# One tensor of chunk slots for four weight matrices, and attention by 64-row and 64-column TensorE tiles

### Which function is being tuned?

```python
# attention: q, k, v are (4, 8, 576, 64); factor = 4
q_d = q.reshape(B, H, S // 4, 4, D).mean(axis=3)   # k_d, v_d alike
out_d = softmax(q_d @ k_d.T / sqrt(D)) @ v_d
out_up = np.repeat(out_d, 4, axis=2)
mask = np.abs(pos[:, None] - pos[None, :]) < 4
out_local = softmax(where(mask, q @ k.T / sqrt(D), -1e9)) @ v
x = (out_up + out_local) laid out as (2304, 512)
# layer 1: w_in (512, 2048), w_out (2048, 512)
h = x @ w_in1
x = (h * (1.0 / (1.0 + np.exp(-h)))) @ w_out1
# layer 2: the same shapes
h = x @ w_in2
out = np.where(h > 0.0, h, np.exp(np.minimum(h, 0.0)) - 1.0) @ w_out2
```

### Which lines change?

The four regions become one tensor of 33 slots of 1024 words. The halves of a chunk lie together in its slot, and a matrix is staged one slot behind (or in other slots free at the time), so that each can be loaded earlier; every chunk has its own load semaphore. The scan of the second matrix goes to ScalarE, as a sum of absolute values in place of a maximum; those of the third and fourth, and their scaling and splitting, are spread over tiles of layer 1. The block-diagonal keys and their zeroing go; each attention matmul (transposes aside) becomes two, one for each head, on 64 of the array's rows (scores, with each head in a PSUM bank of its own) or 64 of its columns (values). The values of both heads then come out on their own partitions, so that one VectorE operation takes them. Hidden and output products of layer 1 share two PSUM banks. TensorE's and VectorE's wait for the constants at the start goes; keep-warm matmuls are 3 instead of 2 at a place.

```diff
-        WORDS = KC * FF
-        WCH = 8
-        region = [sb(f"region{i}", [P, WORDS]) for i in range(4)]
+        CW = 1024
+        WCH = KC * FF // CW
+        FG = FC // WCH
+        slots = sb("slots", [P, (4 * WCH + 1) * CW])
+        FINAL = [0, WCH, 2 * WCH, 3 * WCH]
+        STAGE = [2 * WCH + 1, WCH + 1, 2 * WCH + 1, 3 * WCH + 1]
+        overlay = slots[:, CW * STAGE[3]:]
+        layer2 = slots[:, CW * FINAL[1]:CW * FINAL[2]]
...
+        def stage(i, c):
+
+            return slots[:, CW * (STAGE[i] + c):CW * (STAGE[i] + c + 1)]
+
+        def half(i, h, c):
+
+            n = 2 * CW * (FINAL[i] + c) + CW * h
+            return slots[:, :].bitcast(F16)[:, n:n + CW]
+
+        def final(i):
+            return slots[:, CW * FINAL[i]:CW * (FINAL[i] + WCH)].bitcast(F16)
...
-        h_bank1, y_bank1 = [0, 1], [2, 3]
-        s_bank, pt_bank, o_bank = [4, 5], 6, 7
+        h_bank1, y_bank1 = [0, 1], [0, 1]
+        s_bank, pt_bank, o_bank = [2, 4], 6, 7
         total = psum[:, o_bank, BANK - 1:BANK]
-        w_bank = [psum[:, b, :] for b in (y_bank1[0], y_bank1[0], o_bank, o_bank)]
+        w_bank = [psum[:, b, :] for b in (h_bank1[1], o_bank, o_bank, o_bank)]
...
-                pe.matmul(bank[0:SPH, 0:2 * SP], q_pool[:, par, SPH * i:SPH * i + SPH],
-                          k_pool[:, par].rearrange("p a b -> p (a b)"),
-                          start=True, stop=True).then_inc(scored, 1)
+                for h in range(2):
+                    mm = pe.matmul(bank[0:SPH, h, 0:SP], q_pool[head(h), par, SPH * i:SPH * i + SPH],
+                                   k_pool[head(h), par, :], start=True, stop=True)
+                mm.then_inc(scored, 1)
...
-                mm = pe.matmul(bank[0:QB, 2 * KW * k:2 * KW * (k + 1)], q_sb[:, par, q0:q0 + QB],
-                               k_bd[:, par, :, q0:q0 + KW], start=True, stop=True)
+                for h in range(2):
+                    mm = pe.matmul(bank[0:QB, h, KW * k:KW * (k + 1)], q_sb[head(h), par, q0:q0 + QB],
+                                   k_sb[head(h), par, q0:q0 + KW], start=True, stop=True)
...
-                    mm = pe.matmul(dst[:, 0:2 * SPH], v_pool[0:SPH, par, kh, :],
-                                   prob_t[0:SPH, s % 2, 2 * SPH * kh:2 * SPH * (kh + 1)],
-                                   start=(kh == 0), stop=(kh == 1))
+                    for h in range(2):
+                        c = SPH * (2 * kh + h)
+                        mm = pe.matmul(dst[head(h), 0:SPH], v_pool[0:SPH, par, kh, head(h)],
+                                       prob_t[0:SPH, s % 2, c:c + SPH], start=(kh == 0), stop=(kh == 1))
             else:
                 for k in range(2):
-                    mm = pe.matmul(dst[:, 2 * QB * k:2 * QB * (k + 1)],
-                                   v_loc[0:KW, par, 2 * (i - DSTEPS) + k, :],
-                                   prob_t[0:KW, s % 2, 2 * QB * k:2 * QB * (k + 1)],
-                                   start=True, stop=True)
+                    for h in range(2):
+                        c = QB * (2 * h + k)
+                        mm = pe.matmul(dst[head(h), QB * k:QB * (k + 1)],
+                                       v_loc[0:KW, par, 2 * (i - DSTEPS) + k, head(h)],
+                                       prob_t[0:KW, s % 2, c:c + QB], start=True, stop=True)
...
-            for h in range(2):
-                r = slice(HD * h, HD * h + HD)
-                last = dve.tensor_reduce(
-                    k_pool[r, par, h, :],
-                    k_bd[r, par, h, HALO:HALO + S].rearrange("p (n f) -> p n f", f=FACTOR),
-                    AX.X, ALU.add)
-            last.then_inc(pooled, 1)
+            dve.tensor_reduce(k_pool[:, par, :],
+                              k_sb[:, par, HALO:HALO + S].rearrange("p (n f) -> p n f", f=FACTOR),
+                              AX.X, ALU.add).then_inc(pooled, 1)
...
-            for h in range(2):
-                r = slice(HD * h, HD * h + HD)
-                low = d_up[r, par, 2 * n4 * ls:2 * n4 * (ls + 1)].rearrange("p (k n) -> p k n", k=2)
-                own = src[r, 0:4 * QB].rearrange("p (k h n f) -> p k h n f", k=2, h=2, f=FACTOR)[:, :, h]
-                dst = flat[r, bass.ds(col, 2 * QB)].rearrange("p (k n f) -> p k n f", k=2, f=FACTOR)
-                last = dve.tensor_tensor(dst, own, low.unsqueeze(3).broadcast_to([HD, 2, n4, FACTOR]), ALU.add)
-            last.then_inc(o_used, 1)
+            low = d_up[:, par, 2 * n4 * ls:2 * n4 * (ls + 1)]
+            dst = flat[:, bass.ds(col, 2 * QB)].rearrange("p (n f) -> p n f", f=FACTOR)
+            dve.tensor_tensor(dst, src[:, 0:2 * QB].rearrange("p (n f) -> p n f", f=FACTOR),
+                              low.unsqueeze(2).broadcast_to([P, 2 * n4, FACTOR]), ALU.add).then_inc(o_used, 1)
...
+        def act_weight_sum(act, i, c):
+
+            act.wait_ge(w_in[i][c], 16)
+            act.activation(g_words[:, CW * (c % 4):CW * (c % 4 + 1)], stage(i, c), ACT.Abs,
+                           accum_out=w_max[:, i, c:c + 1]).then_inc(w_chunk_max, 1)
...
+            if i:
+                dve.wait_ge(w_lo, WCH * i + c)
+            dve.tensor_copy(half(i, 0, c), stage(i, c)).then_inc(w_hi, 1)
...
-        TOP_AT, SCALE_AT, SCALED_AT, HI_AT, LO_AT = WCH, WCH + 1, WCH + 2, WCH + 3, WCH + 4
+            pool.tensor_tensor(half(i, 1, c), stage(i, c), half(i, 0, c), ALU.subtract).then_inc(w_lo, 1)
+
+
+        ROW_AT, SCALE_AT = 1, 3
+        SCALED_AT = {1: [3 + c for c in range(WCH)]}
+        SCALED_AT[2] = SCALED_AT[3] = [5, 8, 11, 14, 16, 17, 18, 19]
+        HI_AT = {1: [4 + 2 * c for c in range(WCH)]}
+        HI_AT[2] = HI_AT[3] = [9 + 2 * c for c in range(WCH)]
+        LO_AT = [5 + 2 * c for c in range(WCH)]
+        MAX_AT = {2: [17, 19, 21, 23, 25, 28, 29, 30], 3: [16, 18, 20, 22, 24, 25, 26, 27]}
...
+            elif f < 2 and fresh == (layer == 1):
+
+                pe.wait_ge(y_used, KC * (t if layer == 0 else NT1) + f)
...
+            else:
+                pe.wait_ge(h_used, FC * t + FC - 1 + d)
...
+            load_weight(0, range(0, WCH // 2))
+            load_v(1, 1, True)
+            load_weight(0, range(WCH // 2, WCH))
             load_unit(2, 0, False)
+            load_weight(1, range(0, WCH // 2))
             load_unit(3, 1, False)
-            load_weight(1, True, range(0, 2))
+            load_weight(1, range(WCH // 2, WCH))
             load_unit(4, 0, False)
-            load_weight(1, True, range(2, 4))
             load_unit(5, 1, False)
-            load_weight(1, True, range(4, WCH))
+            sp.wait_ge(w_lo, WCH)
+            load_weight(2)
             with sp.Fori(3, UNITS // 2) as n:
                 load_unit(2 * n, 0, False)
                 load_unit(2 * n + 1, 1, False)
+            sp.wait_ge(o_used, STEPS * UNITS)
             sp.wait_ge(w_lo, 2 * WCH)
-            sp.wait_ge(o_used, STEPS * UNITS)
-            load_weight(2)
-            sp.wait_ge(w_lo, 3 * WCH)
-            sp.wait_ge(h_ready, H1)
             load_weight(3)
...
-            pe.wait_ge(consts, 4)
-            pe_keep_warm(pe, WARM_START)
...
-                    if weight is not None and f == TOP_AT:
+                    for k, half_slot in slots_in(attention, f):
+                        slot_pe(pe, 2 * t + 4, k, SEG, half_slot)
+                    if weight is not None and f == 0:
                         pe_weight_turn(pe, weight)
-                    if weight is not None and f == SCALE_AT:
+                    if weight is not None and f == 2:
                         pe_weight_spread(pe, weight)
+                    if weight is not None and f == 6:
+
+                        pe.wait_ge(w_scale_steps, 3 * weight + 1)
...
-            tile(ATT_TILES, False, before=2)
-            tile(NT1 - 1, False, next_after=0)
+            tile(ATT_TILES, False, weight=2)
+            tile(NT1 - 1, False, weight=3, next_after=0)
...
+                if k in SUM_SLOTS:
+                    act_weight_sum(act, 1, SUM_SLOTS.index(k))
```

More of the change, by code:

```diff
@@ L160, in gated_kernel @@
         vraw_in = sem("vraw_in")
-        w_in = [sem(f"w_in{c}") for c in range(WCH)]
-        consts = sem("consts")
+        w_in = [[sem(f"w_in{i}_{c}") for c in range(WCH)] for i in range(4)]
+        ident_zeroed = sem("ident_zeroed")
+        ident_set = sem("ident_set")
+        mask_set = sem("mask_set")
         mask_steps = sem("mask_steps")
@@ L218, in scores_ap, with head @@
         def scores_ap(s):
-            return psum[:, s_bank[s % 2], :]
+            return psum[:, s_bank[s % 2]:s_bank[s % 2] + 2, :]
+        def head(h):
+            return slice(HD * h, HD * h + HD)
         def pe_scores(pe, base, s, first):
@@ L317, in dve_stats @@
             ls = i - DSTEPS
+            if first and s == DSTEPS:
+                dve.wait_ge(mask_set, 2)
+            band = mask[0:QB, ls:ls + 2].rearrange("p k w -> p (k w)").unsqueeze(1)
             dve.scalar_tensor_tensor(
```

(101 more changed lines are left out.)

184 lines of the change are left out of this document (71 added, 113 removed).

### What did one profiled run look like?

The page is one execution under the profiler, slowest core; times in us unless marked ns, Lnnn a source line. Parts: engine busy times, 40 slices in busy tenths (PEclk is TensorE's granted clock), DMA queues, the critical chain, the costliest instruction groups (busy, mean ns, idle before and its releaser), DMA issues.

```text
span 999.7 us, 17707 instructions
## 1 busy us (share of the span) xinstructions
PE 922.3 (92%) x6151; PEld 637.7 (64%) x6151; DVE 618.9 (62%) x1363; ACT 411.2 (41%) x1187; POOL 173.6 (17%) x172
## 2 busy tenths in 40 slices
PE   5767788999999999999999599699999999999998
PEld 3645566888887888878877386345546455464553
DVE  6896967775857748568457776935617256172550
ACT  3462454361643616436153223623516235162350
POOL 4346137021220212202001602400000000000000
PEclk8896988999999999999999799999999999999999
DMA  8244011011110111100300040000000000000000
GB/s 265 84 115 129 36 37 49 14 49 50 36 48 13 48 48 36 48 13 0 131 39 1 1 169 1 0 11 23 1 31 0 10 21 0 31 0 10 22 1 32
DMA packets 16522, 41.27 MB, mean 41 GB/s; under 512 B 2048, under 2 KB 2048, under 8 KB 16480
## 3 DMA queue, kind: packets, MB, share of 16 engines
q1 hardware_dynamic: 16480, 40.72, 12.5%
HBM read 36.00 MB, written 4.72 MB: 41 GB/s over the span
## 4 chain that ended last, share of the span: by engine, by line
PE 80%; DVE 14%; issue 3%; DMA 1%; ACT 1%; SPq 0%; DVEq 0%; POOL 0%
PE psum L613 33%; PE psum L712 19%; PE psum L664 18%; DVE region L518 3%; PE psum L279 3%; PE psum L240 2%; DVE region L699 2%; DVE w_max L489 2%; DVE g_words L650 2%; PE psum L258 1%; PE psum L274 1%; PE psum L229 1%; DMA region<-in_w_in 1%; DVE region L295 1%; DVE g_words L318 1%
## 5 line engine op out<-in xcount | busy, mean ns | idle before, releaser
L613 PE MATMUL psum<-xs_words,region 128*128 128x288 f16 (+1 forms) x2688 | 397.3, 306 | 27.4 <-DVE gs L640 14.0
L613 PEld LDWEIGHTS psum<-xs_words,region 128*128 128x128 f16 x2688 | 263.4, 99 | 147.5 <-DVE gs L640 14.8
L664 PE MATMUL psum<-g_words,region 128*128 128x288 f16 x1536 | 203.0, 288 | 0.3 <-DVE w_scl L502 0.3
L712 PE MATMUL psum<-region,g_words 128*128 128x512 f16 x864 | 188.1, 379 | 0.0
L664 PEld LDWEIGHTS psum<-g_words,region 128*128 128x128 f16 x1536 | 150.4, 99 | 37.9 <-DVE w_scl L502 0.3
L712 PEld LDWEIGHTS psum<-region,g_words 128*128 128x128 f16 x864 | 84.5, 98 | 100.2
L361 POOL TENSOR_TENSOR prob<-prob,stat 96x408 f32<-96x408 f32 (+1 forms) x80 | 62.7, 784 | 331.9 <-DVE stat L354 331.9
L623 ACT ACTIVATE act<-psum,x_scl 128x288 f32<-128x288 f32 x64 | 32.1, 501 | 152.7 <-PE psum L613 152.7
L535 POOL TENSOR_TENSOR region<-region 128x1024 f16<-128x1024 f32 x32 | 71.8, 2255 | 129.9 <-DVE region L518 129.9
L684 ACT ACTIVATE region<-psum,x_scl 128x384 f32<-128x384 f32 x96 | 55.5, 578 | 75.9 <-PE psum L613 75.8
L721 ACT ACTIVATE region<-psum,x_scl 128x512 f32<-128x512 f32 x18 | 12.4, 687 | 164.8 <-PE psum L712 164.8
(11 more groups left out here) (74 smaller groups left out, 943.2 us busy)
## 6 DMA issues: line engine op xcount, KB each, us to landing
region<-in_w_in SPq DMA_DIRECT2D x16, 512.0 KB, 9.6
region<-in_w_out SPq DMA_DIRECT2D x16, 512.0 KB, 6.5
region<-in_v_win SPq DMA_DIRECT2D x16, 306.0 KB
region<-in_k_t SPq DMA_DIRECT2D x32, 145.5 KB, 3.1
region<-in_q_t SPq DMA_DIRECT2D x16, 288.0 KB, 2.9
region<-in_v_rows SPq DMA_DIRECT2D x32, 144.0 KB
out<-region SPq DMA_DIRECT2D x18, 256.0 KB, 2.0
```

Source lines behind the costliest of these rows:

```text
L613: mm = pe.matmul(dst, w[:, a, f // FG, c, P * (f % FG):P * (f % FG) + P], xs[:, b, c, :], start=(c == 0 and (a, b) == (0, 0)), stop=(c == ...
L664: mm = pe.matmul(dst, w_out1_parts[:, a, d, f, :], g1[:, b, f, :], start=(f == 0 and (a, b) == (0, 0)), stop=(f == FC - 1 and (a, b) == PA ...
L712: mm = pe.matmul(dst, g2[:, b, f, P * o:P * o + P], w_out2_parts[:, a, f, :], start=(f == 0 and (a, b) == (0, 0)), stop=(f == FC - 1 and ( ...
```

### How fast was the old version?

| | before |
|---|---|
| time, median of 3 (lowest to highest) | 1003.6 us (1001.48 to 1003.86) |
| profiled execution, its own time | 1001.54 us |
| span in the profile | 999.7 us |
| TensorE busy | 922.3 us (92%) |
| VectorE busy | 618.9 us (62%) |
| ScalarE busy | 411.2 us (41%) |
| GpSimd busy | 173.6 us (17%) |
| mean granted TensorE clock | 0.967 |

### What was expected?

TensorE was taken to set the time where kept full, with losses at the start, first tile and around layer 2's weights. Savings 7 + 12 + 17 + 20 = 56 us from 1003.6 gave 947 us, range 918 to 975 us.

### Did it help?

New time over old: 0.9644, so faster.

| | before | after |
|---|---|---|
| time, median (lowest to highest) | 1002.5 us (999.2 to 1003.9) | 966.4 us (963.5 to 969.2) |
| ratio to before, 95% interval | | 0.9644 (0.9605 to 0.9684) |
| span of the profiled execution | 999.7 us | 961.6 us |
| TensorE busy | 922.3 us | 907.1 us |
| VectorE busy | 618.9 us | 562.1 us |

Before has one more run here than in the table ahead of the prediction. The kernel became 36 us faster, 3.6%. These are windows of the kernel after: the start, tile 1, tile 2, tiles 7 and 8, and layer 2's first and second hidden parts.

What follows compares the result with a forecast made beforehand.

Steps and rivals of the forecast that it cites:

- forecast of 56 us: Whole kernel: the saving summed from start 7, first tile 12, tiles 7 and 8 with layer 2 17, attention matmuls 20 us.
- The start, counted at 7 us: Start: TensorE's constants wait, block-diagonal zeroing and half of VectorE's key pooling and value adding go, saving an estimated 7 us.
- 5.2 us wait for constants: Start: TensorE's 5.2 us wait for the constants was to go, as part of the 7 us.
- Tile 1, counted at 12 us: First tile, 24 us over a steady one: ScalarE's scan frees VectorE early, eight splits remain, so half, 12 us, returns.
- Tiles 7 and 8 and layer 2's first hidden part, counted at 17 of 26.5 us: Losses of 13 and 13.5 us there: loads, scans and scaling move ahead, VectorE takes more work, so 17 us return.
- VectorE's busy sum in the two tiles, 74.7 us: Tiles 7 and 8: VectorE had 74.7 us of work in 110.17 us and must take more, splits above all.
- Half tiles, counted at 20 us: Attention matmuls halved, one per head, side by side: 4 us a tile over six tiles, 24 us, weighted to 20.
- The way to the slower side that the forecast named: Half tiles run serially, adding 6 us a tile; VectorE limits tiles 7 and 8, which return nothing: about 1020 us.
- the likeliest case: Whole kernel: the predicted time of 947 us, within a range of 918 to 975 us.

### Why the kernel became 36 us faster, and where the forecast of 56 us was off

The kernel went from 1002.5 to 966.4 us. Two causes of about the same size make it up, and a third adds a little. The lighter attention, alone on the kernel before, gave 985.1 against 999.6 us, all of it in the start (9.2 us) and in tiles 2 to 6 (8.7 us). The second matrix gave about 14 us: its scan is over before tile 1 begins, and its scaling and rounding start earlier in the tile, so tile 1 fell from 88.9 to 75.0 us; with this scan on VectorE in tile 1 again, and the steps that follow it in their old places, the tile took 91.5 us and the kernel 979.7. The new places of the third and fourth matrix gave 8 us net: about 12 for the third, and 4 lost again by the fourth.

- **The start, counted at 7 us: right in size, only half right in cause.** It gave 7.7 us. With the attention part alone it gave 9.2 us, and the 5.2 us wait for constants that the forecast named first was still there (3.9 us). What held of the step is VectorE's part: it is busy in the start 63.8 us against 75.5, and with the attention part alone zeroing is 2.7 us less, pooling 2.9, adding values 4.3 and scaling pooled values 1.9. Which of these the start follows wasn't tried. That 7 and 7.7 agree is in part luck, since the wait for the constants was counted and proved not to be needed for the gain.
- **Tile 1, counted at 12 us: right.** It gave 13.9. The reason given was that the scan is gone from VectorE while its roundings remain. With the scan back in tile 1 TensorE waits 7.2 us for its result, against 0.2 us, so 7 of the 16.5 us hang on the scan. The rest came back with the scan and the later steps together, which weren't tried apart.
- **Tiles 7 and 8 and layer 2's first hidden part, counted at 17 of 26.5 us: the direction right, the size off, through a sum that doesn't say what it was taken to say; it gave 7.8.** Layer 2's hidden part did fall from 44.7 to 31.2 us, but the two tiles rose from 110.2 to 115.85. With the fourth matrix handled in layer 2 again they took 98.3 us (51.12 + 47.17), the hidden part 44.9, and the kernel 960.8 us: this half of the move only changed the stall's place.

  The forecast compared VectorE's busy sum in the two tiles, 74.7 us, with the room in them. But eight roundings stood in it at 2.07 us each, held up by GpSimd's low halves beside them, where one alone takes 0.69 us: some 11 of the 74.7 us were waiting and not work. After, sixteen roundings take 0.69 us each, because each waits for the low half before it, and other operations are held up in their place. So the sum after is 73.8 us, no more than before, and still 22 us are lost against two tiles of 47.17 us.

  Two things that a sum doesn't show weigh about 10 us each when one alone is taken away. GpSimd's low halves (2.13 us) stretch VectorE's two-input operations beside them from 0.45 to 2.24 us and hold its next rounding back; with zeros written by ScalarE in their place the two tiles took 106.1 us. And the maximum for the next tile stands behind roundings and scans in VectorE's queue, so that TensorE waits 4.3 and 5.5 us for it; with the maximum alone moved ahead of them the tiles took 105.9 us and the kernel 955.6.

  The two waits are 9.7 us, and behind each the granted clock was below 1.00, which cost another 3.6 us; waits of 3.7 us came in their place, and that leaves 9.6 of the 10.0 us measured. The two things overlap, as without the low halves the waits for the maximum were 4.6 us shorter too. They were not tried together, so how much of the 22 us both would return is open.

  The Trainium skill says in "GPSIMD Engine Reference", section "Key points", that GpSimd contends for SBUF with VectorE operations that have two SBUF inputs; the trace agrees with 2.24 against 0.45 us, and with a one-input scan that kept its 1.21 us. Two inputs are not the only case, as the roundings before (one input, 2.07 us against 0.69) show.
- **Half tiles, counted at 20 us: the mechanism right, the size off.** The forecast had 4 us for a tile, out of 10 us that the local scores and values were busy in one; by when the next matmul starts they held TensorE for 8.0 us (six groups of 0.69 and six of 0.65). A steady tile went from 62.55 to 60.82 us, 8.7 us for five. The heads do run side by side: a group of local scores holds TensorE for 0.53 us against 0.69 before and 0.88 with both heads on the same rows. But the overlap is partial, 23% off a group and not half. Over the six groups of local scores (0.69 to 0.53), the six of local values (0.65 to 0.48) and eight pooled ones (0.49 to 0.40) that is 2.7 us. About 1 us of it goes back, since twelve layer matmuls ahead of a change to half tiles take 1.57 us where they took 1.47, and a steady tile has 13 such changes. The Trainium skill has a cause for this in "TensorEngine Tiling (Array Packing)", section "Key Properties": a change of the tiling mode drains the array. The trace fits it, with 0.1 us each time; the drain itself doesn't show in the rows.
- **The way to the slower side that the forecast named** was half tiles one after another, at 6 us more for a tile, with stalls not returned: about 1020 us. With the scores of both heads on the same rows a steady tile took 1.3 us more than before; only the scores were so placed, so with the values too it would be somewhat more. An estimate is twice the 3.0 us that the scores cost, less the 1.7 us that a steady tile gains now: some 4 us for a tile and not 6.

The time of 966.4 us lay within the range given, 918 to 975 us, but 19 us above the likeliest case. The half tiles gave 11 us less than counted (8.7 for 20), and tiles 7 and 8 with layer 2's hidden part 9 us less (7.8 for 17).

### What carries over to other kernels?

Before work is moved into a stretch of another engine, its place in the receiving engine's queue should be settled first: whatever releases the bottleneck goes ahead of it, and here that alone was worth 10 us of 22 lost. A busy sum mixes work with time held up beside GpSimd, so operations with two SBUF inputs (0.45 us, or 2.24) and float32 to float16 roundings (0.69 us, or 2.07 on average) should be looked up in the trace with and without GpSimd beside them. Splitting the scores for two heads paid only with the halves on different parts of the array, and then by less than half, so cost a group by when the next one starts and not by the mean of its records.

### What did the runs show that had not been expected?

- Four half-row float32 matmuls (64x102, eight records) hold TensorE for 0.88 us when all use the same rows, although two full-row ones with twice the columns (four records) hold it for 0.69 us.
- In the start, the speed of TensorE and the stage's length did not go together. The attention part alone had a granted clock of 0.50 (1.2 GHz) from 25 to 75 us, with keep-warm matmuls of 407 ns (30 to 70 us), and still the start was 9 us shorter than before, where they took 303 ns. TensorE had time over: it was busy 65.0 of 96.65 us before and 74.8 of 87.44 us there.
- In the run with both heads on the same rows the recorded clock in the start is 1.00 while the same keep-warm matmuls take 411 ns, as long as at the recorded 0.50 above. The other matmuls that the edit leaves alone are as slow there as at 0.50 (the values at L298 381 ns against 380). The rows don't tell why, nor which of the two is right; where they disagree, compare a matmul that no edit touches.
